# Issuing the attention scores of two heads together, block by block, in an attention and MoE kernel

**Profile.** The page is one execution under the profiler, slowest core; times in us unless marked ns, Lnnn a source line. Parts: engine busy times, 40 slices in busy tenths (PEclk is TensorE's granted clock), DMA queues, the critical chain, the costliest instruction groups (busy, mean ns, idle before and its releaser), DMA issues.

```text
span 2254.1 us, 28709 instructions
## 1 busy us (share of the span) xinstructions
PE 2231.0 (99%) x11560; PEld 2016.6 (89%) x11560; DVE 701.3 (31%) x1333; ACT 450.6 (20%) x1140; POOL 80.2 (4%) x71
## 2 busy tenths in 40 slices
PE   8989999999999999999999999999999999999999
PEld 6779999899989989998998999899999899999998
DVE  4754223212221321232132123122223343433433
ACT  4641112111111211121121112111112331211211
POOL 3431000000000000000000000000000000000000
PEclk9999999999999999999999999999999999999999
DMA  5420002001100100010010002001100100100001
GB/s 156 146 74 1 1 2 65 11 1 28 47 1 1 56 20 1 19 56 1 1 47 29 1 10 65 3 1 38 38 1 1 38 20 1 57 1 18 34 29 42
DMA packets 34498, 65.23 MB, mean 29 GB/s; under 512 B 3952, under 2 KB 5968, under 8 KB 34384
## 3 DMA queue, kind: packets, MB, share of 16 engines
q1 hardware_dynamic: 34384, 63.48, 9.3%
HBM read 58.75 MB, written 4.72 MB: 28 GB/s over the span
## 4 chain that ended last, share of the span: by engine, by line
PE 97%; DVE 1%; issue 1%; ACT 0%; DMA 0%; DVEq 0%; ACTq 0%; POOL 0%; SPq 0%
PE ps L848 30%; PE ps L847 30%; PE ps L846 30%; PE ps L761 2%; PE ps L775 2%; PE ps L788 1%; PE ps L757 1%; PE ps L800 0%; PE ps L924 0%; DVE x_lo L538 0%; ACT x_hi L390 0%; DVE probsT L532 0%; PE ps L841 0%; DMA v_sb<-v_loc 0%; DVE acc L728 0%
## 5 line engine op out<-in xcount | busy, mean ns | idle before, releaser
L846 PE MATMUL ps<-x_hi,w_hi 128*128 128x384 f32 x2112 | 713.0, 338 | 1.1 <-DVE prod L692 1.1
L848 PE MATMUL ps<-x_hi,w_lo 128*128 128x384 f32 x2112 | 712.4, 337 | 0.0
L847 PE MATMUL ps<-x_lo,w_hi 128*128 128x384 f32 x2112 | 709.7, 336 | 0.0
L591 DVE SCALAR_TENSOR_TENSOR h_lo<-ps,h_hi 128x384 fp32r<-128x384 f32 x384 | 214.1, 558 | 1180.2 <-ACT h_hi L424 1180.2
L848 PE MATMUL ps<-w_hi,h_lo 128*128 128x512 f32 x1368 | 541.1, 396 | 0.0
L847 PE MATMUL ps<-w_lo,h_hi 128*128 128x512 f32 x1368 | 539.9, 395 | 0.0
L846 PE MATMUL ps<-w_hi,h_hi 128*128 128x512 f32 x1368 | 534.3, 391 | 1.9 <-issue 1.8
L424 ACT ACTIVATE h_hi<-ps 128x384 fp32r<-128x384 f32 x384 | 188.9, 492 | 1351.2 <-PE ps L848 1351.2
L846 PEld LDWEIGHTS ps<-x_hi,w_hi 128*128 128x128 f32 x2112 | 397.6, 188 | 21.3 <-issue 1.8
L847 PEld LDWEIGHTS ps<-x_lo,w_hi 128*128 128x128 f32 x2112 | 397.4, 188 | 19.0
L848 PEld LDWEIGHTS ps<-x_hi,w_lo 128*128 128x128 f32 x2112 | 396.8, 188 | 0.0
(11 more groups left out here) (90 smaller groups left out, 774.5 us busy)
## 6 DMA issues: line engine op xcount, KB each, us to landing
raw<-stream SPq DMA_DIRECT2D x164, 256.0 KB, 2.6
out<-acc SPq DMA_DIRECT2D x18, 256.0 KB, 2.1
v_sb<-v_loc SPq DMA_DIRECT2D x8, 384.0 KB, 4.5
q_sb<-q_str SPq DMA_DIRECT2D x8, 315.0 KB
k_sb<-k_str SPq DMA_DIRECT2D x8, 315.0 KB
v_sb<-v_str SPq DMA_DIRECT2D x8, 315.0 KB
k_sb<-k_loc SPq DMA_DIRECT2D x8, 304.0 KB, 3.3
q_sb<-q_loc SPq DMA_DIRECT2D x8, 288.0 KB, 2.8
```

Source lines behind the costliest of these rows:

```text
L591: nc.vector.scalar_tensor_tensor(h_lo[:, f, :], h_bank[f % 4][:, 0:TT], 0.0, h_hi[:, f, :].bitcast(fp32), ALU.max, ALU.subtract).then_inc( ...
L846: nc.tensor.matmul(out_ap, a_hi, b_hi, start=first, stop=False)
L847: nc.tensor.matmul(out_ap, a_hi, b_lo, start=False, stop=False)
L848: return nc.tensor.matmul(out_ap, a_lo, b_hi, start=False, stop=last)
```

**Old kernel.**

| what | value |
|---|---|
| median of 3 runs | 2282.1 us |
| profiled execution: its own time, its span | 2255.97 us, 2254.1 us |
| busy over the span: PE, PEld, DVE, ACT, POOL | 99%, 89%, 31%, 20%, 4% |
| granted TensorE clock, mean | 0.996 of full speed |
| busy from 100 to 120 us (attention): PE, DVE, ACT, POOL | 19.91, 14.23, 13.76, 8.71 us of 20 |
| inverse of the row sums on DVE (add, reciprocal), mean | 166 ns and 188 ns |

**Reference program.**

```python
# q, k, v: (4, 8, 576, 64); heads 0-3 local mask, heads 4-7 strided mask, stride 32
scores = scale * np.matmul(q, k.transpose(0, 1, 3, 2))
scores = np.where(masks[None, :, :, :], scores, -1000000000.0)
scores = scores - np.max(scores, axis=-1, keepdims=True)
attn = np.exp(scores)
attn = attn / (np.sum(attn, axis=-1, keepdims=True) + 1e-09)
attn_out = np.matmul(attn, v)
...
h = np.maximum(x @ w1[e], 0.0)            # 8 experts, 2304 tokens, 512 -> 1024 -> 512
out += P[:, e:e + 1] * (h @ w2[e])
...
return (silu * val @ w_out)               # 512 -> 1536 -> 512
```

**Patch.** TensorE's scores function now issues both heads of a pair at once: the two masks, then each block's product of the even head followed by the same block's product of the odd head. It is called in the odd windows only, for the next two heads, and waits once for the exponentials of all heads before them. No other engine's program is changed.

```diff
-        def scores(b, h):
+        def scores(b, h, first=False):
             rows, keys, n = shape_of(h)
-            j, half_of = (h % H) // 2, (h % 2) * D
-            if h % 2 == 0:
-                pe.wait_ge(job_loaded[j], b * 48 + (48 * (h // H) + 48))
-            if not (isinstance(b, int) and b == 0 and h < 2):
-                pe.wait_ge(exp_done, b * H + (h - 1))
-            sb = s_bank[h % 2]
-            part = slice(half_of, half_of + D)
-            for first, count in ((0, 4), (4, n - 4)):
+            j = (h % H) // 2
+            pe.wait_ge(job_loaded[j], b * 48 + (48 * (h // H) + 48))
+            if not first:
+                pe.wait_ge(exp_done, b * H + h)
+            for i0, count in ((0, 4), (4, n - 4)):
...
-                nc.tensor.matmul(sb[0:rows, first * P:(first + count) * P], ident16[0:rows, 0:rows], m, start=True,
-                                 stop=False)
-                for i in range(first, first + count):
-                    k0 = i * rows
-                    last = nc.tensor.matmul(sb[0:rows, i * P:i * P + keys], q_sb[part, j, i * rows:(i + 1) * rows],
-                                            k_sb[part, j, k0:k0 + keys], start=False, stop=i == first + count - 1)
-            last.then_inc(scores_done, 1)
+                for sb in s_bank:
+                    nc.tensor.matmul(sb[0:rows, i0 * P:(i0 + count) * P], ident16[0:rows, 0:rows], m, start=True,
+                                     stop=False)
+                for i in range(i0, i0 + count):
+                    for k, sb in enumerate(s_bank):
+                        part = slice(k * D, (k + 1) * D)
+                        last = nc.tensor.matmul(sb[0:rows, i * P:i * P + keys],
+                                                q_sb[part, j, i * rows:(i + 1) * rows],
+                                                k_sb[part, j, i * rows:i * rows + keys], start=False,
+                                                stop=i == i0 + count - 1)
+                        if i == n - 1:
+                            last.then_inc(scores_done, 1)
...
         def window(b, h, last):
-            if not (last and h + 2 >= H):
-                scores(b, h + 2)
+            if h % 2 and not (last and h + 1 >= H):
+                scores(b, h + 1)
...
         def first():
...
-            scores(0, 0)
-            scores(0, 1)
-            scores(0, 2)
+            scores(0, 0, first=True)
             pe.wait_ge(consts, 1)
             turn(0, 0)
```

More of the change, by code:

```diff
@@ L753, in scores @@
                 if is_local(h):
-                    m = mask_loc[0:rows, first // 4:first // 4 + count, :].rearrange("p i k -> p (i k)")
+                    m = mask_loc[0:rows, i0 // 4:i0 // 4 + count, :].rearrange("p i k -> p (i k)")
                 else:
                     m = mask_str[0:rows, 0:count, :].rearrange("p i k -> p (i k)")
-                nc.tensor.matmul(sb[0:rows, first * P:(first + count) * P], ident16[0:rows, 0:rows], m, start=True,
-                                 stop=False)
```

**Forecast.** TensorE was taken to set the pace in attention: 3.7 us of new waits less 0.8 us of overlap a pair, over some 15 pairs +43 us, the MoE unchanged. Forecast 2323 us, between 2296 and 2346 us.

**After the run.** New time over old: 1.0137, so slower.

| | before | after |
|---|---|---|
| median | 2265.43 us (10 runs, 2250.39 to 2282.92) | 2295.0 us (10 runs, 2292.61 to 2299.97) |
| ratio | 1 | 1.0137, 95% interval 1.0099 to 1.0175 |
| profiled execution: its time, its span | 2255.97, 2254.1 us | 2294.12, 2292.3 us |
| first product of the experts, from the start of the span | 173.18 us | 212.06 us |
| from there to the end of the span | 2080.9 us | 2080.2 us |

The kernel became slower by 30 us by the medians and by 38.2 us between the two profiled executions. (The kernel before varies from run to run by 1.4%, the changed one by 0.3%; the profiled execution of before is among its fast ones.) All of it has arisen before the experts' first product; the 2080 us behind it are unchanged.

What follows compares the result with a forecast made beforehand.

Steps and rivals of the forecast that it cites:

- the lost lead: Attention: scores of head h+2 no longer cover VectorE's copying of head h-1's transposes; claimed stall about 3.0 us a pair.
- A wait of about 3.0 us behind the scores of every pair: TensorE before values(h-1): waits for VectorE's bias, x_lo, inverse and first copy; 3.35 us summed, 2.8 in better cases, 3.0 taken.
- About 0.7 us more in the even windows: TensorE between turn(h) and values(h): no scores stand there, so the copy is bare, about 0.7 us with the handover.
- The overlap of the two heads' products counted at half, 0.8 us a pair: Q-k products on different row halves: full overlap would save 1.6 us a pair, some 25 us; half was counted.
- strongest way to a faster kernel: Attention: products overlap fully and VectorE's series is mostly hidden, giving about 2257 us; faster by over 1% had chance 0.05.
- +2.9 us a pair over some 15 pairs: Attention's net sum: a pair gains 3.7 us of waits and loses 0.8 us by overlap, +43 us in all.

**Why the forecast held, and where its sum was off.**

The forecast was slower: 2323 us, +41 us on a median of 2282.1 us. Measured were 2295.0 us, +30 us on a median of before that came out at 2265.4 us over ten runs. In absolute terms that is a microsecond below the stated range (2296 to 2346 us); as a difference it lies inside it.

The main cause of the outcome is the lost lead. Before, a head's scores were issued two heads ahead of its transposes and covered the work between; now the scores of a pair end just before VectorE, ScalarE and GpSimd need them, and TensorE stands idle behind each pair for 2.6 to 3.3 us. In all it waits 48.5 us for copied transposes, against 7.5 us before. Two kernels in which no products overlap show the price of the late end by itself: with the even head's scores ending together with the odd head's the kernel took 2318.6 us, with all of the even head's issued first 2286.2 us, 32 us less (33 us by the start of the experts' first product).

That the idle time comes from a chain through several in-order queues, and not from one instruction in a wrong place, was shown by moving it. With VectorE's row maxima (the bias) of the even head put behind its copy-out the kernel still took 2292.7 us, because the wait came back in front of the next values and transposes; with GpSimd's weight subtraction moved behind the even head's normalisation too it took 2268.9 us, by the medians level with the kernel before (1.0008, 0.9972 to 1.0044). The lead isn't won back whole by this: the gain of the overlap is in that time, and a wait of 2.47 us ahead of the values is still in its trace.

- **A wait of about 3.0 us behind the scores of every pair**, from VectorE's series of bias (row maxima), x_lo (its part of the output of the pair before), inverse of the row sums and first copy of the transposes: right in mechanism and size. The trace shows 2.6 to 2.7 us for pairs with the strided mask and 3.2 us for those with the local one.
- **About 0.7 us more in the even windows**, where no scores stand between transposes and values: too high. The records show 0.2 to 0.4 us there, mostly.
- **The overlap of the two heads' products counted at half, 0.8 us a pair**: mis-sized. The overlap is complete: 16 products in 1.15 us, which is 1.6 us a pair. With both heads on the same row half and all else equal the kernel took 2318.6 us, so it gives 24 us. The Trainium skill, in TensorEngine Tiling (Array Packing), Key Properties, states that different tiles of the array can load weights and multiply in parallel; this trace agrees, by 1.15 us against 2.14 us. The forecast's strongest way to a faster kernel asked for this overlap and for a hidden series on VectorE; only the first came.
- **What the sum left out: the clock.** The idle wait is followed by a fall of the granted clock from 1.00 to 0.50, and the values and transposes behind it take 1.7 to 2.2 us and 1.22 us in place of 1.20 and 0.71 us. With the wait filled by 16 products a pair that nothing reads, the clock stayed at 1.00 from 60 to 160 us (0.79 in the changed kernel) and the kernel took 2276.4 us, 14 to 19 us less (by the start of the experts' first product, by the medians). The Trainium skill, in TensorE: Matmul & The Clock Gate, "HAM oscillation — how this bites in real kernels", describes a kernel whose waits bring it back to the slow clock at every tile; here waits on VectorE do the same at nearly every pair.
- **+2.9 us a pair over some 15 pairs**: the sum per pair was near. From the first strided pair of one batch of four pairs to that of the next the kernel before took 39.4, 33.0 and 32.5 us, the changed one 45.1, 44.0 and 46.8 us: +1.4, +2.8 and +3.6 us a pair, 2.6 on average. That it was so near is luck: the overlap counted 0.8 us too small and the even windows some 0.4 us too high nearly cancel the clock, 0.9 us a pair, that was not counted. The first batch was slow before as well, so fifteen equal pairs were too many. The terms as printed would give 2282 + 43 = 2325 us and not 2323, and the lower end of the range, 2296 us, comes out only without the 0.7 us of the even windows.

In one sum, for the two profiled executions: the experts' first product starts 38.9 us later. The overlap gives 25 us, the clock costs 14 us, and some 50 us remain for the bare waits. The first two are measured by runs of their own, the clock's as the net gain of the filled wait; the 50 us are the remainder, beside the 41 us by which TensorE's recorded wait for copied transposes grew.

It is not settled whether the interleave can be worth anything with the lead kept: that would need score banks for a second pair beside the eight PSUM banks that the kernel already uses, and it wasn't tried. At this place it is no gain over issuing both heads one after the other, which took 2286.2 us, since the even head's scores are then done 2 us earlier and VectorE's series runs under the odd head's.

**What to carry to other kernels.**

Issuing two units of work together makes both end last: ask which engine was living on the earlier end of the first, and add up the in-order work of every engine between that end and the next thing the busy engine needs. Moving one instruction out of such a chain may show only the next link: here the first move brought 2 us by the medians and the second 24 us more (4 and 17 us by the start of the experts' first product). An idle wait of TensorE can cost more than its length, because here what followed it ran at the slower clock: count it in the sum from rows at either level.

**What the runs showed of the hardware.**

- Two f32 products on partitions 0 to 63 and 64 to 127, issued in turn to different PSUM banks, overlap completely: 16 instructions in 1.15 us against 2.14 us on one half.
- Between the mask products over 126 rows and the first 64-row product TensorE's weight loads pause in the records, and the pause goes with the length of the masks: 0.39 us behind two of 512 columns, 0.25 us behind one (in the kernel before), 0.06 us behind two of 128 columns. The Trainium skill, in TensorEngine Tiling (Array Packing), Key Properties, says that a change of tiling mode drains the engine; no row here shows such a drain apart from the masks, and the shortest pause would leave it little room.
- A wait of 2.6 to 3.3 us was followed by the slow clock at nearly every pair of the changed kernel. In the kernel before, one of 0.67 us at 62.2 us was followed by a clock of 0.50 from 64 to 66 us, but one of the same length at 96.2 us was not (1.00 from 98 to 100 us): the length of the wait alone doesn't tell.
- Extra work on the busiest engine made the kernel faster: 16 products a pair that nothing reads took 1.96 us of a wait and gave 14 to 19 us.
